# Second dense product laid out with its columns on the partitions: gate without transposes, rows turned afterwards

## What was changed

The second dense product is issued with the weights as the stationary operand and the activations as the moving one, so x2 comes out with 128 of its columns on the partitions of each bank. The gate's matmuls take x2 as it is, all sixteen in one step. The transposes now make rows out of x2 for the stores: for the first two chunks in steps between the slices of the next chunk, for the last chunk at the head of the experts' block, on TensorE, ScalarE and SyncE. ScalarE waits for each bank by itself where it copies a finished chunk. The stores of the first two chunks stand further back in SyncE's order, and GpSimd issues the fourth weight load before its wait for the stores. The buffer of the gathered rows is shared with the attention's output, and the tile loop has its last tile outside.

```diff
 def dense_mlp(...)
-        x2_t = stage[:].rearrange("p a (b c) -> p (a b) c", b=2)
+        x2_rows = stage[:].rearrange("p a (b c) -> p (a b) c", b=2)
 ...
@@ sync
             def store(c):
                 for k in range(4):
-                    sp.wait_ge(x2_out, 4 * c + k + 1)
+                    sp.wait_ge(turned_copied, 4 * c + k + 1)
 ...
-                    sp.dma_start(x2_dram[rows, :], x2[:, k, :]).then_inc(x2_stored, 16)
+                    sp.dma_start(x2_dram[rows, :], x2_rows[:, k, :]).then_inc(x2_stored, 16)
 ...
-            store(0)
 ...
-                if m == 35:
-                    store(1)
-            store(2)
+                if m in (11, 43):
+                    store(m // 43)
@@ scalar
             def outputs(c, again):
-                act.wait_ge(x2_summed, NF * c + NF)
                 act.wait_ge(x_lo_done, KD)
                 if again:
-                    act.wait_ge(x2_stored, 64 * c + 16)
                     act.wait_ge(x2_turned, 4 * c + 1)
                 for k in range(4):
+                    if k < 3:
+                        act.wait_ge(x2_block, 3 * c + k + 1)
+                    else:
+                        act.wait_ge(x2_summed, NF * c + NF)
                     act.activation(x2[:, k, :], x2_ps[k][:], ACT.Copy).then_inc(x2_out, 1)
@@ vector, gate_step
                 if f < 4:
                     dve.wait_ge(x2_turned, 4 * c + f + 2)
-                    dve.tensor_copy(x2_t[:, :, P * f:P * f + P], turn_ps[:]).then_inc(turned_copied, 1)
-                if f == 5:
+                    if f == 0:
+                        dve.wait_ge(x2_stored, 64 * c + 16)
+                    dve.tensor_copy(x2_rows[:, f, :], turn_ps[:]).then_inc(turned_copied, 1)
+                if f == 4:
                     dve.wait_ge(logits_ready, c + 1)
 ...
-            for f in range(6):
-                gate_step(NC - 1, f)
+            gate_step(NC - 1, 4)
@@ tensor, down
-                    rows = slice(P * k, P * k + P)
+                    cols = slice(P * k, P * k + P)
                     for x, z in ((act_hi, 0), (act_hi, 1), (act_lo, 0)):
-                        op = pe.matmul(x2_ps[k][:], x[f % 3][:, rows], weights(f, z)[:, 1, :],
+                        op = pe.matmul(x2_ps[k][:], weights(f, z)[:, 1, cols], x[f % 3],
                                        start=f == 0 and (x, z) == (act_hi, 0), stop=f == NF - 1 and x is act_lo)
+                    if f == NF - 1 and k < 3:
+                        op.then_inc(x2_block, 1)
                 op.then_inc(x2_summed, 1)
+            def gate_logits(c):
+                pe.wait_ge(consts_in, 48)
+                if later(c, 1):
+                    pe.wait_ge(logits_done, c)
+                for k in range(4):
+                    for a in range(KD):
+                        if k == 0:
+                            pe.wait_ge(x2_out, 4 * c + a + 1)
+                        op = pe.matmul(logit_ps[:, E * k:E * k + E], x2[:, a, P * k:P * k + P], gate[:, a, :],
+                                       start=a == 0, stop=a == KD - 1)
+                op.then_inc(logits_ready, 1)
+
+            def rows_step(c, k):
+                if later(4 * c + k, 1):
+                    pe.wait_ge(turned_copied, 4 * c + k)
+                for a in range(KD):
+                    op = pe.transpose(turn_ps[:, a, :], x2[:, a, P * k:P * k + P], identity[:])
+                op.then_inc(x2_turned, 1)
 ...
                     down(c, f)
-                    if later(c, 1) and f < 5:
-                        gate_step(c - 1, f)
+                    if later(c, 1) and f == 0:
+                        gate_logits(c - 1)
+                    if later(c, 1) and f < 4:
+                        rows_step(c - 1, f)
             all_chunks(pe, chunk)
-            for f in range(5):
-                gate_step(NC - 1, f)
+            gate_logits(NC - 1)
 def experts(...)
+        rows_turned_ps = [turn_ps, ht_ps[0], ht_ps[1], y_ps[1][:].rearrange("p (a c) -> p a c", a=KD)]
 ...
-            with engine.Fori(1, (T_MAX + 1) // 2) as i:
+            with engine.Fori(1, T_MAX // 2) as i:
 ...
+            with engine.If(T_MAX - 1 < total):
+                tile(T_MAX - 1, 0, T_MAX // 2)
@@ sync, behind the store of row zero
+            for k in range(4):
+                sp.wait_ge(x2_rowed, k + 1)
+                at = 1 + N - 512 + P * k
+                sp.dma_start(x2_dram[at:at + P, :], x2_rows[:, k, :]).then_inc(x2_stored, 16)
@@ gpsimd
-            pool.wait_ge(x2_stored, 16 * N // P + 16)
             pool.wait_ge(w_loaded[1], 16)
             pool.dma_start(ring[:, 3 * SLOT:4 * SLOT], w_split[1, 1]).then_inc(w_loaded[1], 16)
+            pool.wait_ge(x2_stored, 16 * N // P + 16)
             pool.wait_ge(row_zero, 16)
@@ scalar, first thing
+            for k in range(4):
+                act.wait_ge(x2_turned, k + 1)
+                act.activation(x2_rows[:, k, :].rearrange("p (a c) -> p a c", a=KD), rows_turned_ps[k][:],
+                               ACT.Copy).then_inc(x2_rowed, 1)
@@ tensor, first thing
+            for k in range(4):
+                for a in range(KD):
+                    op = pe.transpose(rows_turned_ps[k][:, a, :], x2[:, a, P * k:P * k + P], identity[:])
+                op.then_inc(x2_turned, 1)
 ...
             pe.wait_ge(valued, 4)
+            pe.wait_ge(x2_rowed, 4)
```

More of the change, by code:

```diff
@@ L719, in dense_mlp @@
 def dense_mlp(nc, consts, tables, made, ring, w2, w_split, w_loaded, x2_stored, stage, w_parts, staged, w_in_out, xT,
-              s, b, w_gate, x2_dram, logits):
+              act_f, s, b, w_gate, x2_dram, logits):
     identity, ones = consts
@@ L747, in dense_mlp @@
         x_lo = sbuf("x_lo", [P, KD, 512], F32R)
-        act_f = sbuf("act_f", [P, 3, 512])
         act_hi = [spare[1][:, x, :] for x in range(2)] + [sbuf("act_hi2", [P, 512], F32R)[:]]
@@ L762, in dense_mlp @@
         (consts_in, w_hi_done, w_lo_done, x_hi_done, x_lo_done, h_ready, squared, act_done, act_hi_done,
-         act_lo_done, x2_summed, x2_out, x2_turned, turned_copied,
+         act_lo_done, x2_summed, x2_block, x2_out, x2_turned, turned_copied,
          logits_ready, logits_done, relued, w2_hi_done, w2_lo_done) = [sem(x) for x in (
              "consts_in", "w_hi_done", "w_lo_done", "x_hi_done", "x_lo_done", "h_ready", "squared",
-             "act_done", "act_hi_done", "act_lo_done", "x2_summed", "x2_out", "x2_turned",
+             "act_done", "act_hi_done", "act_lo_done", "x2_summed", "x2_block", "x2_out", "x2_turned",
              "turned_copied", "logits_ready2", "logits_done", "relued", "w2_hi_done", "w2_lo_done")]
@@ L946, in chunk @@
                         weights_lo(f + AHEAD)
-                    if later(c, 1) and 1 <= f <= 6:
+                    if later(c, 1) and 1 <= f <= 5:
                         gate_step(c - 1, f - 1)
@@ L983, in down @@
                 op.then_inc(x2_summed, 1)
[L985 to L990, removed]
+            def gate_logits(c):
+                pe.wait_ge(consts_in, 48)
+                if later(c, 1):
                     pe.wait_ge(logits_done, c)
-                if f < 4:
+                for k in range(4):
@@ L993, in gate_step @@
                     for a in range(KD):
[L994 to L1001, removed]
-                                       start=a == 0, stop=a == KD - 1)
-                    if k == 3:
-                        op.then_inc(logits_ready, 1)
+                        if k == 0:
+                            pe.wait_ge(x2_out, 4 * c + a + 1)
@@ L1044, in routing_constants, with experts @@
                        pattern=[[1, P]], channel_multiplier=-1).then_inc(made, 1)
-def experts(nc, consts, tables, ring, w_split, w_loaded, x2_stored, logits, x2_dram, out):
+def experts(nc, consts, tables, ring, w_split, w_loaded, x2_stored, logits, xg, xT, x2_dram, out):
     identity, ones = consts
@@ L1062, in sem @@
             return ctx.enter_context(nc.semaphore(name))
-        xg = sbuf("xg", [P, (T_MAX + 2) * DM])
+        x2 = xT[:, :, 0:512]
+        x2_rows = xT[:, :, 1024:1536]
         l_max = sbuf("l_max", [P, T_ALL])
@@ L1111, in experts @@
         table_ps = y_ps[1][:, 0:3 * T_PAD].rearrange("p (k t) -> p k t", k=3)
-        (zeroed, r, exp_done, counted, ranked, valued, rows_tabled, tabled, planned, row_zero, x_there, x_moved, x_turned, x_hi_done,
+        (zeroed, x2_turned, x2_rowed, r, exp_done, counted, ranked, valued, rows_tabled, tabled, planned, row_zero, x_there, x_moved, x_turned, x_hi_done,
          x_lo_done, h_ready, relu_done, h_turned, h_hi_done, h_lo_done, y_ready, y_done, placed,
@@ L1116, in experts @@
             sem("e_" + x) for x in (
-                "zeroed", "routing", "exp", "counted", "ranked", "valued", "rows_tabled", "tabled", "planned", "row_zero", "x_there", "x_moved",
+                "zeroed", "x2_turned", "x2_rowed", "routing", "exp", "counted", "ranked", "valued", "rows_tabled", "tabled", "planned", "row_zero", "x_there", "x_moved",
```

(10 more changed lines are left out.)

## The program it belongs to

```python
x = attn_out.transpose(0, 2, 1, 3).reshape(1536, 512)
h = x @ w_in                                  # 512 -> 2048
g = s * np.maximum(h, 0.0) ** 2 + b
x2 = g @ w_out                                # 2048 -> 512
logits = x2 @ w_gate                          # 512 -> 8 experts
expert_idx = np.argmax(logits, axis=1)
probs = softmax(logits); gate_w = probs[arange(N), expert_idx]
for e in range(8):
    xe = x2[expert_idx == e]
    out[expert_idx == e] = gate_w * (np.maximum(xe @ w1[e], 0.0) @ w2[e])   # 512 -> 1024 -> 512
```

## Where the time went without the edit

| what | before |
|---|---|
| median of three runs | 872.93 us (869.79 to 872.97) |
| the profiled execution: its own time, its span | 871.1 us, 869.3 us |
| TensorE matmul busy | 788.7 us (91% of the span) |
| VectorE, ScalarE, GpSimd busy | 417.6, 358.2, 341.7 us |
| chain that ended last: TensorE, DMA, issue | 20%, 4%, 2% of the span |
| its DMA part | ring<-w_split (expert weights), 4% |
| moved by DMA | 197.71 MB, mean 227 GB/s |
| granted TensorE clock, mean | 0.96 |

### Profiler output for the unedited kernel

One profiled execution on the slowest core, in us unless ns is written; L12 is line 12 of the kernel. 1 busy time (PEld: TensorE's weight loads), 2 busy tenths in 40 slices (PEclk: granted clock), 3 DMA queues, 4 the chain that ended last, 5 costly groups with the idle time before them and its releaser, 6 DMA issues. The chain is left out here.

```text
span 869.3 us, 13167 instructions
## 1 busy us (share of the span) xinstructions
PE 788.7 (91%) x3962; PEld 603.6 (69%) x3963; DVE 417.6 (48%) x728; ACT 358.2 (41%) x616; POOL 341.7 (39%) x369
## 2 busy tenths in 40 slices
PE   4599998999989975999999999999859979999995
PEld 3566565666656634888788878888748757787774
DVE  4667787777877645554534453433342111121120
ACT  4566767667666734443422223222103212223221
POOL 5446647575574643000166666650044000000043
PEclk9599999999999997999999999999859999999998
DMA  8319586695854783330276768878776999500992
GB/s 195 146 47 329 186 274 230 212 311 211 288 204 177 291 290 106 114 97 25 97 262 222 248 235 273 280 243 363 265 280 172 426 433 431 216 0 0 430 402 85
DMA packets 79211, 197.71 MB, mean 227 GB/s; under 512 B 31551, under 2 KB 41791, under 8 KB 72002
## 3 DMA queue, kind: packets, MB, share of 16 engines
q1 hardware_dynamic: 73986, 121.71, 41.9%
q0 software_dynamic: 5184, 75.50, 22.0%
HBM read 123.78 MB, written 74.45 MB: 228 GB/s over the span
## 5 line engine op out<-in xcount | busy, mean ns | idle before, releaser
L359 ACT ACTIVATE probs<-probs,low 128x768 f32<-128x768 f32 x96 | 90.0, 937 | 72.0 <-DVE probs L484 71.4
L633 PEld LDWEIGHTS probs_turned_ps<-identity,probs 128*128 128x128 f32 x576 | 66.1, 142 | 76.3 <-issue 29.3
L969 PE MATMUL h_ps<-x_hi,ring 128*128 128x512 f32 x336 | 113.1, 397 | 0.0
L633 PE MATMUL probs_turned_ps<-identity,probs 128*128 128x128 f32 x576 | 100.5, 285 | 13.1 <-DVE probs_t L491 8.6
L484 DVE TENSOR_SCALAR_CACHE_REDUCE probs<-work_ps 128x768 f32<-128x768 f32 x96 | 91.3, 951 | 43.0 <-PE work_ps L568 41.1
L887 ACT ACTIVATE act_f<-act_f,scale_bias 128x512 f32<-128x512 f32 x48 | 39.2, 817 | 171.7 <-DVE act_f L941 171.6
L568 PE MATMUL work_ps<-k,q 128*128 128x384 f32 (+1 forms) x384 | 95.3, 374 | 10.8 <-DVE q L446 6.2
L298 POOL TENSOR_TENSOR w_parts<-w_raw,w_parts 128x1024 fp32r<-128x1024 f32 x42 | 99.6, 2371 | 7.7 <-POOL w_parts L295 7.7
L1336 DVE TENSOR_TENSOR in_place<-ht_ps,h_hi 128x512 fp32r<-128x512 f32 x32 | 22.1, 692 | 152.0 <-ACT h_hi L1223 152.0
L1405 PE MATMUL h_ps<-ring,xg_hi 128*128 x256 | 85.1, 414 | 6.3 <-DMA ring<-w_split 3.7
L792 POOL CAST ring<-attn_t 128x512 fp32r<-128x512 f32 x48 | 32.8, 683 | 144.3 <-DMA attn_t<-in_moe_w_dram 144.2
(11 more groups left out here) (190 smaller groups left out, 1310.9 us busy)
## 6 DMA issues: line engine op xcount, KB each, us to landing
ring<-w_split POOLq DMA_DIRECT2D x16, 4096.0 KB, 18.8
w_split<-w_parts SPq DMA_DIRECT2D x40, 1024.0 KB, 5.3
w_raw<-in_moe_w_dram SPq DMA_DIRECT2D x40, 512.0 KB, 6.2
attn_t<-in_moe_w_dram SPq DMA_DIRECT2D x48, 256.0 KB, 3.1
w_split<-ring SPq DMA_DIRECT2D x48, 256.0 KB, 2.1
w_split<-attn_t SPq DMA_DIRECT2D x48, 256.0 KB, 2.5
w_raw<-in_moe_w_in_dram SPq DMA_DIRECT2D x16, 256.0 KB, 2.7
w_raw<-in_moe_w_out_dram SPq DMA_DIRECT2D x16, 256.0 KB, 3.1
```

What stands on the lines that cost most here:

```text
L359: act.activation(probs[e][:, t, :], probs[e][:, t, :], ACT.Exp, bias=low[e][:, t:t + 1], scale=-1.0, accum_out=sums[e][:, t:t + 1]).then_i ...
L633: op = pe.transpose(pt[c][:, P * t:P * t + P], probs[e][:, 3 * c + t, P * block_no:P * block_no + P], identity[:])
L969: op = pe.matmul(h_ps[f % 2][:], weights(f, z)[:, 0, cols], x[:, a, :], start=a == 0 and (z, x) == (0, x_hi), stop=a == KD - 1 and z == 1)
```

## Measured

New time over old: 1.0071, so slower.

The changed kernel took 878.64 us (median of five, 876.77 to 881.51) against 872.93 us before: 1.0071 times as long, with a 95% interval of 1.0053 to 1.0089. It is slower by 0.7%, some 6 us. In the profiled executions the span went from 869.3 to 875.0 us.

What follows compares the result with a forecast made beforehand. TensorE was taken to bound the kernel up to 616.2 us, then a serial path. Logits about 6.2 us earlier, less 0.3 to 1.5 us for transposes, net about 5.3 us, gave 867.6 us, range 864.0 to 870.8.

Steps and rivals of the forecast that it cites:

- three of the four copies move under the last down products: Last chunk's gate: three of ScalarE's four copies run during the last down projection; one of about 0.5 us stays behind.
- the logits take sixteen matmuls of 0.12 us: Last chunk's gate: logit matmuls take about 2 us, partly under the remaining copy; logits copied out near 618.8, not 625.0.
- VectorE's longer wait costs TensorE 0.3 us per chunk: Earlier chunks: logits in one piece make VectorE wait some 2 us longer for its first turned block; 0.3 us allowed.
- the 5.3 us of the gate and the transposes: Net gain around the last gate: about 6.2 us earlier logits, less 0.3 to 1.5 us of transposes that show.
- the expert stage moves as a whole with the logits: After the gate: first weight load behind the gathers, at 670.24, hangs on the row list at 637.00, so all moves.
- sixteen transposes show with 0.3 to 1.5 us: Ahead of the routing's first matmul: sixteen transposes take 2 to 3.5 us, of which 0.3 to 1.5 us shows.
- the stores of x2's last rows, which the gathers need, land in up to 8.6 us, just as the row list is known: Before the gathers: last store issued near 622.5, landing near 631, just as the row list would be known.
- the strongest one to a slower kernel: Stores sharing queues with weight loads: landing 20 us after issue, gathers start 5 us later, 878 us; slower overall 0.07.

## Afterwards

### Why the prediction was wrong

The main cause: the gate's earlier end could not be used, and three losses stood around it. The dense loop ended 2.3 us later (behind a burst of narrow logit matmuls TensorE's granted clock fell to half), the experts' block could not start before GpSimd's weight load had landed (3.4 us behind the logits' copy, 0.5 before), and the rows' stores landed only behind the next weight load (first gather 3.8 us behind the row list, 1.1 before). With all three taken away (in the loop the logits in four pieces behind the transposes, the third load issued by SyncE, the fourth issued behind the stores) the kernel took 868.93 us, 0.9976 of the time before; as changed it took 1.0071 of it.

Point by point, against a forecast of 867.6 us:

- **That three of the four copies move under the last down products** was right: one ScalarE copy of 0.60 us stands behind them (some 0.5 was forecast).
- **That the logits take sixteen matmuls of 0.12 us** was a mis-sized term: the price was taken from a row with eight records for one block of 128 rows, which the code issues as four matmuls, so sixteen matmuls are 32 records. They took 4.43 us, not 2, and with the loop's 2.3 us the logits were copied at 622.85 instead of the forecast 618.8. With all three losses away they took 3.92 us and were copied at 618.93.
- **That VectorE's longer wait costs TensorE 0.3 us per chunk** named the right place, but stood outside the sum (867.6 is 872.93 less the 5.3 us of the gate and the transposes), and the clock, which cost more, was put at nothing. In the changed kernel's profile TensorE's waits for VectorE came to 0.3 us in all (0.9 before), yet the loop took 278.7 us instead of 275.6 up to the third weight load: the granted clock read 0.91 instead of 1.00 in the two 20 us stretches behind the logit matmuls. With the logits in four pieces ahead of the transposes inside the loop the clock read 1.00, but TensorE waited 2.0 us for VectorE; with the pieces behind the transposes both were gone, the loop took 274.7 us and the kernel 874.17 us.
- **That the expert stage moves as a whole with the logits** was the step that failed outright: it left out what else the experts' block waits for. The block started at 626.26 us, 3.2 us after VectorE was idle, because GpSimd's drain at the end of the dense block lasted until its third load of expert weights had landed (613.3 plus 12.70 us). Before, that drain ended at 624.7, so there was half a us to win, whatever the gate did. With this load issued by SyncE the idle time in front of the block was 0.33 us and the kernel took 876.28 us.
- **That sixteen transposes show with 0.3 to 1.5 us** was nearly right: the first routing matmul came 3.31 us after the block's start instead of 1.48, 1.8 us later, with the first four transposes at 1.09 us, where 0.66 us was the row that they were priced by; the granted clock there was 0.50.
- **That the stores of x2's last rows, which the gathers need, land in up to 8.6 us, just as the row list is known** failed: they took 12 us, because the fourth weight load now goes out ahead of them, and the first gather left 3.8 us behind the row list instead of 1.1. Stores stuck beside this load were the way named as the strongest one to a slower kernel, 878 us. The way was there, but that its time nearly came out (878.64) is luck: it had stores landing 20 us after an issue near 622.5, and the last one was issued at 630.6, because the block started late, and landed in 12. Alone it cost only part of the loss: with the load put behind the stores again they landed in 2.0 us, the first gather was then waited for 6.3 us behind the load, and the kernel took 876.41 us.

Added up for the first weight load behind the gathers, which the forecast had 5.3 us earlier than before: misses of 4.0 us at the logits, 2.9 at the block's end, 0.9 at the transposes, 2.6 at the stores and 0.3 up to the load make 10.7 us, so 5.4 us later than before; measured, 5.5. The same rows of the kernel with the three losses away show that the forecast's net gain was out of reach with this order of loads: its block started 6.1 us earlier than before, as much as the forecast gave the logits and in part because its loop ended 1.4 us earlier, but its first weight load behind the gathers went out only 2.5 us earlier, because the first gather was waited for behind the fourth load, 6.5 us instead of 3.5, and the row list came 0.5 us later behind the block's start than before.

On the stores: from 632 to 638 us, with load and stores both in flight, the load's queue and the stores' queue moved 80 packets each, 2.62 MB against 0.16 MB, some 33 KB against 2 KB for a packet. The Trainium skill, page "DMA: Bandwidth & Descriptors", section "Queues, rings and completion order", says that each DMA engine goes round the queues it has work for, a whole packet at a time. The trace agrees, with 80 packets to 80.

### What to carry to other kernels

Before counting a gain at the end of a stage, look for what else ends the stage: the drains at the block's end, with the transfers that each engine has in flight, are in the trace, and a near-tie there (here half a us) caps the gain. A store of small packets beside a load of large ones can hang until the load is through (here 12.2 us from issue to landing, 2.0 without the load), so the order of issue between them decides, even where the queues differ. Narrow matmuls put together in one piece may be dearer than the same ones spread between wide ones, both for the clock and for the engine that waits behind them. And a price taken from a trace is a price for one record: count the records of a call before multiplying.

### What the runs showed of the hardware

- GpSimd's drain at the end of a block waits for its weight load to land: 13.72, 12.70, 12.58 and 14.92 us in four kernels (before, as changed, with the third load by SyncE, and with all losses away), where the last 4 MB load that it had issued landed 13.5, 12.5, 12.4 and 14.8 us after its issue. SyncE's drain took 0.12 us with such a load just issued.
- TensorE's granted clock fell from the 2.4 GHz to the 1.2 GHz level while the engine was busy without a gap; what stood before the fall were 32 matmul records of 8 columns (3.63 us) and four transposes. Inside the loop, eight such records at a time left it at 2.4 GHz (1.00 in both stretches) in every profile that had them so. The Trainium skill, page "TensorE: Matmul & The Clock Gate", section "Part 1: The HAM clock gate", says that the clock is set by how busy the array has lately been. The busy share of the profile (20.00 us of 20.00) would not have told this fall, and no run here shows what is counted.
- The loop with the burst took different times in three profiles: 278.7 us (as changed), 280.7 (fourth load moved) and 281.9 (third load moved) up to the third load, against 275.6 before. Two things differ between them: the granted clock from 440 to 460, 520 to 540 and 540 to 560 us (0.91, 0.91, 1.00; 0.91, 0.98, 0.93; 0.91, 0.95, 0.88), and TensorE's waits for VectorE (0.3, 1.8 and 1.7 us).
- The clock at the head of the experts' block differed between kernels too: the eleven last routing matmuls behind the sixteen transposes took 2.47 us at a granted clock of 0.50 in the changed kernel, and 1.35 us in five of the other kernels with these transposes, at 1.00 where it was read. No run here shows why.
- A gather issued while a weight load was in flight on the same GpSimd queue landed behind it: it was waited for 6.3 us, where the first gather of the kernel before landed in 3.5 us.
